# VectorE's stages over four steps, and late weight pieces in halves on three semaphores

## The chip, the cores and the metric

The kernel runs on one core of a Trainium2 chip. The metric is the device time of one execution in microseconds. The engines are TensorE (PE in the rows; PEld is its weight load), VectorE (DVE), ScalarE (ACT), GpSimd (POOL) and SyncE (SP), whose queue sends nearly all transfers. An instruction counter that engines raise and wait for is called a semaphore.

## What is computed

Three layers follow each other: a delta-rule attention over 4 batches, 8 heads, 768 tokens and head dimension 48; a soft mixture of 8 experts; a feed-forward layer. All is float32.

```
# attention: a state of 48 x 48 for each batch and head
k_n = k / (norm(k) + 1e-6)
for t in range(768):
    y[t] = q[t] @ state
    state = state + beta[t] * outer(k_n[t], v[t] - k_n[t] @ state)
# x: [3072, 384], from y
# mixture: softmax over tokens, 8 experts x 4 slots, softmax over slots
slot_input = softmax(x @ phi, axis=0).T @ x
slot_out[e] = relu(slot_input[e] @ w1[e]) @ w2[e]      # w1: 384 x 1024, w2: 1024 x 384
x = softmax(x @ phi, axis=1) @ slot_out
# feed-forward
out = leaky(x @ w_in) @ w_out
```

## The kernel before

**Tiles and steps.** The attention cuts the tokens into 24 tiles of 32 (NTILE), and four batches times 32 tokens fill the 128 partitions. Step g of the loop deals with tile g. TensorE multiplies the keys and queries of tile g with the state (`old_values`, L451, and `old_outputs`), turns queries of a tile ten ahead (`turned_queries`), multiplies the residual with the tile's inverse (`new_values`, L500), forms the change of the state (`state_change`, L533), the outputs, and the scores of a tile ahead. VectorE forms the residual (`resid`, L936: values minus old values) and adds the change to the state (L956, four instructions). ScalarE copies the new values `u` (L739) between L500 and L533. So L451, the residual, L500, the copy, L533 and the state add make a loop that goes once around in each step.

**The inverse.** Each tile needs the inverse of a 32 x 32 triangle. VectorE makes it for four tiles (a batch m, GROUP = 4) at a time, in stages that lie over the steps before: `unpack` (a 32 x 32 block transpose of 128 x 1024 into `lower`), `norms` (ten small instructions, L844 to L865, of which each waits for the one before, then `scaled`), 15 solve steps of two instructions each (a product, L878, and a subtraction, L881, each of 30 to 128 elements a partition), `back_turned` (a transpose of 128 x 1024 into `inv_t`) and `back_tok` (one of 128 x 512 into `inv_tok`). `batch_at(g, n)` is true in step 4m - n. A stage stands either ahead of the state add of its step or behind it; behind it means ahead of the next residual. All of it is on VectorE's one queue, in program order.

**GpSimd** scales the values (L407), makes `first_half` from `inv_tok`, `whole_t` from `inv_t` and `bridge` from the grams (L395), and masks the scores `m_ring` (L424, 128 x 512). It sets `inv` to zero once for each batch, after both transposes of the batch before.

**SP's queue.** In each step it sends keys and queries of a tile 12 ahead (until step 11) and values of a tile 3 ahead. Three pieces of `w1[4]` go in early steps. From step 14 on the other weight pieces go, in `paced`: there are two semaphores in turn, and a piece waits until the last one on its semaphore has landed, so two are in flight at most. A piece of the first layer is 128 x 1024 (512 KB). They wait for `y_full` (outputs of the step before) and, from step 16 on, also for `dS_full`, that is for L533 of the step itself. The places are ones that the attention gives free. The last paced ones are parts of the second layer: `w2[0]` and the rest of `w2[1]`. Then `w2[3]`, the rest of `w2[2]` and `w2[4]` go whole (1.5 MB for an expert), and `w2[5]` to `w2[7]` when TensorE has ended the hidden product of the first four experts (L1324), whose weights they overwrite. TensorE waits for `w1` ahead of L1324, for the first four of `w2` ahead of L1343 of group 0, and for the last four ahead of L1343 of group 1. Behind them come `w_in` and `w_out` in pieces of 768 KB.

The feed-forward layer (from about 327 us on) runs in the code of `feed_forward_phase`, which the change leaves alone.

## Time and profile before

The median of three runs is 570.15 us (566.23 to 573.25). The profiled execution took 566.07 us, of which 564.2 us are its span, from the first to the last instruction.

| | value |
|---|---|
| median of 3 runs | 570.15 us |
| profiled execution | 566.07 us, span 564.2 us |
| mean granted TensorE clock | 0.933 of 2.4 GHz |
| TensorE busy | 508.8 us (90%) |
| VectorE busy | 338.0 us (60%) |
| ScalarE busy | 273.8 us (49%) |
| GpSimd busy | 143.1 us (25%) |
| chain that ended last | PE 73%, DVE 13%, issue 5%, DMA 4% |
| read from memory | 45.91 MB |

The profile's slices cut the span into 40 parts of 14.1 us. The digits are tenths of busy time; PEclk is the granted clock in tenths, and GB/s what the transfers moved:

```profile
## 2 busy tenths in 40 slices
PE   7889989979978887798995997999999999999997
PEld 4578867868867776687522357999999999999997
DVE  2898768567676767543552148565565655655653
ACT  4875757647646524242311073454454544544542
POOL 9944353433443524540000324000000000000000
PEclk9987999979979959976989898999999999999999
DMA  9943334364331235656799910010010010100101
GB/s 147 167 74 62 64 69 79 84 138 73 54 56 31 57 98 152 171 185 210 228 331 374 380 44 2 1 57 0 0 56 0 12 43 0 56 0 0 56 1 56
```

The attention takes slices 0 to 18, the mixture about 19 to 22, and the feed-forward layer the rest.

### The profile page before, as it was taken

The numbers are of one execution on the slowest core, as the hardware profiler recorded it, in microseconds if no ns is written. First come the engines' busy times: TensorE is split into PE (matmuls) and PEld (weight loads), VectorE is DVE, ScalarE is ACT, GpSimd is POOL, SyncE is SP. The second block draws the span as 40 slices with busy tenths as digits, with TensorE's granted clock in tenths as the row PEclk, the third lists the DMA queues.
The fourth block names the chain that finished last, engine by engine and source line by source line (L and its number), as shares of the span: only waits on it lengthen the run. The fifth ranks groups of instructions, "written<-read, shape, count | busy, mean of one in ns | idle before, by whom it ended". The sixth has DMA issues, their size and how long they took to land.

```text
span 564.2 us, 19792 instructions
## 1 busy us (share of the span) xinstructions
PE 508.8 (90%) x8282; PEld 438.2 (78%) x8282; DVE 338.0 (60%) x676; ACT 273.8 (49%) x614; POOL 143.1 (25%) x202
## 2 busy tenths in 40 slices
PE   7889989979978887798995997999999999999997
PEld 4578867868867776687522357999999999999997
DVE  2898768567676767543552148565565655655653
ACT  4875757647646524242311073454454544544542
POOL 9944353433443524540000324000000000000000
PEclk9987999979979959976989898999999999999999
DMA  9943334364331235656799910010010010100101
GB/s 147 167 74 62 64 69 79 84 138 73 54 56 31 57 98 152 171 185 210 228 331 374 380 44 2 1 57 0 0 56 0 12 43 0 56 0 0 56 1 56
DMA packets 91243, 51.74 MB, mean 92 GB/s; under 512 B 72577, under 2 KB 86049, under 8 KB 91169
## 3 DMA queue, kind: packets, MB, share of 16 engines
q1 hardware_dynamic: 87296, 48.47, 33.2%
q0 software_dynamic: 1152, 1.59, 1.5%
q10 hardware_dynamic: 2720, 0.59, 0.7%
q8 instruction: 59, 0.97, 0.7%
q14 instruction: 16, 0.12, 0.1%
HBM read 45.91 MB, written 4.72 MB: 90 GB/s over the span
## 4 chain that ended last, share of the span: by engine, by line
PE 73%; DVE 13%; issue 5%; DMA 4%; ACT 2%; SPq 1%; POOL 1%; DVEq 0%; ACTq 0%; POOLq 0%
PE turned L1491 6%; PE turned L1489 6%; PE turned L1490 6%; PE deep L533 5%; PE deep L1474 4%; PE turned L559 3%; PE mixed L1489 3%; PE mixed L1490 3%; PE kept L1491 3%; PE mixed L1491 3%; PE kept L1490 3%; PE kept L1489 3%; DVE state L956 3%; DMA w<-in_moe_w_dram 3%; PE mixed L500 3%
## 5 line engine op out<-in xcount | busy, mean ns | idle before, releaser
L1532 DVE TENSOR_TENSOR g_full<-leaked,deep 128x512 f32<-128x512 f32 x96 | 66.0, 688 | 91.2 <-ACT leaked L1507 90.7
L1507 ACT ACTIVATE leaked<-deep 128x512 f32<-128x512 f32 x96 | 57.4, 599 | 106.0 <-PE deep L1474 106.0
L956 DVE TENSOR_TENSOR state<-state,deep 64x384 f32<-64x384 f32 x92 | 50.8, 552 | 50.1 <-PE deep L533 47.9
L1537 DVE TENSOR_TENSOR g_lo<-g_full,g_hi 128x512 fp32r<-128x512 f32 x96 | 70.9, 738 | 0.2
L1489 PE MATMUL turned<-w_hi,g_hi 128*128 128x384 f32 x192 | 64.4, 336 | 0.0
L1491 PE MATMUL turned<-w_hi,g_lo 128*128 128x384 f32 x192 | 64.3, 335 | 0.0
L1490 PE MATMUL turned<-w_lo,g_hi 128*128 128x384 f32 x192 | 64.3, 335 | 0.0
L1512 ACT CAST g_hi<-g_full 128x512 fp32r<-128x512 f32 x96 | 58.8, 612 | 3.6 <-DVE g_full L1532 3.6
L500 PE MATMUL mixed<-resid,whole_t 64*64 64x48 f32 x736 | 29.5, 231 | 20.5 <-DVE resid L936 17.7
L500 PEld LDWEIGHTS mixed<-resid,whole_t 64*64 64x64 f32 x736 | 26.6, 147 | 25.4 <-issue 25.4
L1474 PE MATMUL deep<-c_stack,m_stack 128*128 (+1 forms) x96 | 38.0, 399 | 0.0
L1489 PE MATMUL mixed<-w_hi,g_hi 128*128 128x384 f32 x96 | 32.8, 342 | 4.7 <-DVE g_lo L1537 4.7
L533 PE MATMUL deep<-u,k_raw 32*128 32x96 f32 x736 | 31.3, 312 | 5.8 <-ACT u L739 4.0
L1489 PEld LDWEIGHTS turned<-w_hi,g_hi 128*128 128x128 f32 x192 | 36.3, 189 | 0.0
L1490 PEld LDWEIGHTS turned<-w_lo,g_hi 128*128 128x128 f32 x192 | 36.3, 189 | 0.0
L1491 PEld LDWEIGHTS turned<-w_hi,g_lo 128*128 128x128 f32 x192 | 36.2, 188 | 0.0
L395 POOL TENSOR_TENSOR bridge<-gram,constants 128x256 f32<-128x256 f32 x24 | 15.0, 623 | 83.3 <-PE turned L475 83.2
L813 ACT COPY x_all<-kept 128x384 f32<-128x384 f32 x24 | 11.5, 479 | 49.8 <-PE kept L539 49.8
L739 ACT COPY u<-mixed 128x384 f32<-128x384 f32 x24 | 11.5, 479 | 48.0 <-PE mixed L500 48.0
L533 PEld LDWEIGHTS deep<-u,k_raw 32*128 32x128 f32 x736 | 27.0, 216 | 10.0 <-ACT u L739 5.2
L539 PE MATMUL kept<-u,m_ring 64*64 64x48 f32 x768 | 33.1, 240 | 0.9 <-issue 0.9
L261 ACT COPY gram<-deep 32x256 f32<-32x256 f32 x88 | 32.0, 363 | 3.2 <-PE deep L578 1.9
(208 smaller groups left out, 1200.4 us busy)
## 6 DMA issues: line engine op xcount, KB each, us to landing
w<-in_moe_w_dram SPq DMA_DIRECT2D x24, 512.0 KB, 4.4
w<-in_moe_w_dram SPq DMA_DIRECT2D x5, 1536.0 KB, 14.0
v_raw<-in_v_dram SPq DMA_DIRECT2D x96, 48.0 KB, 2.1
out_dram<-out_sb SPq DMA_DIRECT2D x24, 192.0 KB, 1.9
k_raw<-in_k_dram SPq DMA_DIRECT2D x88, 48.0 KB, 3.1
w<-in_moe_w_dram SPq DMA_DIRECT2D x6, 576.0 KB, 5.1
w_in_sb<-in_moe_w_in_dram SPq DMA_DIRECT2D x4, 768.0 KB, 12.7
w_out_sb<-in_moe_w_out_dram SPq DMA_DIRECT2D x4, 768.0 KB, 12.8
```

The lines of the kernel that those rows point to most:

```text
L500: return nc.tensor.matmul(mixed[half(c), own_heads(h)], whole_t[g % 2][half(c), h].rearrange("p b c -> p (b c)"), values[half(c), h, :], s ...
L533: last = nc.tensor.matmul(deep[:, b, two_heads(p)], k_raw[part(b), g % RING_K, 2 * p:2 * p + 2, :].rearrange("p r d -> p (r d)"), u[g % 2] ...
L539: return nc.tensor.matmul(kept[half(c), own_heads(h)], m_ring[half(c), mt(g), h, :], u[g % 2][half(c), h, :], start=(g == 0 and h == 0), s ...
L956: nc.vector.tensor_tensor(own, own, gain[:, :, :, par, :], ALU.add).then_inc(state_ready, 1)
L1474: nc.tensor.matmul(h_ps[k % SLOTS][:], m_stack[:, k * P:(k + 1) * P], c_stack[:, bass.ts(t, GT)], start=True, stop=True).then_inc(h_done, 1)
L1489: nc.tensor.matmul(out_ps[i][:, 0:DM], hi, w_hi[k // HALF_KF][:, k % HALF_KF, :], start=(k == 0), stop=False)
L1490: nc.tensor.matmul(out_ps[i][:, 0:DM], hi, w_lo[k // HALF_KF][:, k % HALF_KF, :], start=False, stop=False)
L1491: last = nc.tensor.matmul(out_ps[i][:, 0:DM], lo, w_hi[k // HALF_KF][:, k % HALF_KF, :], start=False, stop=(k == KF - 1))
L1507: nc.scalar.mul(leaked[k % 2][:], h_ps[k % SLOTS][:], LEAK).then_inc(scaled_done, 1)
L1512: nc.scalar.copy(g_hi[slot][:], g_full[(k - 1) % 2][:]).then_inc(hi_done, 1)
L1532: nc.vector.tensor_tensor(g_full[k % 2][:], leaked[k % 2][:], h_ps[k % SLOTS][:], ALU.max).then_inc(max_done, 1)
L1537: nc.vector.tensor_tensor(g_lo[slot][:], g_full[(k - 1) % 2][:], g_hi[slot][:].bitcast(F32), ALU.subtract).then_inc(lo_done, 1)
```

## The change

**VectorE.** The stages of a batch are dealt anew. In steps 4m-5, 4m-4, 4m-3, 4m-2 and 4m-1 there stood before (ahead of the state add | behind it): unpack | norms and scaling; solve steps 0-3 | 4-6; 7-10 | 11-14; back_turned | back_tok; nothing. Now: unpack | nothing; norms | scaling and solve steps 0-1; 2-7 | 8-10; 11-14 | back_turned; back_tok (with the next batch's unpack) | nothing.

**Pieces.** `paced` sends each piece as two halves of 64 partitions, on three semaphores in turn, so up to three halves are in flight. From step 16 on pieces no longer wait for `dS_full`. `w2[0]` and the rest of `w2[1]` go whole and without pacing, on `w2_loaded[0]`.

```
-    piece_loaded = [sem(f"piece_loaded{i}") for i in range(2)]
+    piece_loaded = [sem(f"piece_loaded{i}") for i in range(3)]
...
         def paced(load, e, f):
-            i = sum(sent) % 2
-            if sent[i]:
-                sp.wait_ge(piece_loaded[i], 16 * sent[i])
-            load(e, f, piece_loaded[i])
-            sent[i] += 1
+            for r in range(2):
+                i = sum(sent) % len(sent)
+                if sent[i]:
+                    sp.wait_ge(piece_loaded[i], 16 * sent[i])
+                load(e, f, piece_loaded[i], half(r))
+                sent[i] += 1
...
-            if g >= 16:
-                sp.wait_ge(dS_full, min(g + 1, NTILE - 1) if g < 23 else NTILE - 1)
...
-        for f in (slice(0, 3), slice(3, 6), slice(6, 8)):
-            paced(part_of_second, 0, f)
+        all_sent.extend(sent)
+        load_expert(sp, w2_sb[0], w2, 0, w2_loaded[0])
         sp.wait_ge(u_full, NTILE)
-        for f in (slice(2, 5), slice(5, 8)):
-            paced(part_of_second, 1, f)
-        all_sent.extend(sent)
+        load_piece(sp, w2_sb[1], w2, 1, slice(2, 8), w2_loaded[0])
...
+            if (m := batch_at(g, BACK - 1)) is not None:
+                back_tok(m)
             if (m := batch_at(g, UNPACK)) is not None:
                 unpack(m)
             if (m := batch_at(g, SOLVE_A)) is not None:
-                solve_steps(m, 0, 4)
+                norms(m)
             if (m := batch_at(g, SOLVE_B)) is not None:
-                solve_steps(m, 7, 11)
+                solve_steps(m, 2, 8)
             if (m := batch_at(g, BACK)) is not None:
-                back_turned(m)
+                solve_steps(m, 11, HALF - 1)
...
-            if (m := batch_at(g, UNPACK)) is not None:
-                norms(m)
             if (m := batch_at(g, SOLVE_A)) is not None:
-                solve_steps(m, 4, 7)
+                scale_lower(m)
+                solve_steps(m, 0, 2)
             if (m := batch_at(g, SOLVE_B)) is not None:
-                solve_steps(m, 11, HALF - 1)
+                solve_steps(m, 8, 11)
             if (m := batch_at(g, BACK)) is not None:
-                back_tok(m)
+                back_turned(m)
```

VectorE's queue before, from the transpose `inv_tok` of step 6 to the residual of step 8 (`resid_105` and `resid_104` are the two buffers of the residual, `lower` the unpacked grams, `small` the norms):

```order
L893 STREAM_TRANSPOSE inv_tok<-inv 128x16x32
L936 TENSOR_TENSOR resid_105<-v_raw,mixed 128x384
L835 STREAM_TRANSPOSE lower<-gram_90 128x1024
L956 TENSOR_TENSOR state<-state,deep 64x8x48 x4
L844 TENSOR_SCALAR small<-small 128x32
L846 RECIPROCAL small<-small 128x32
L848 TENSOR_TENSOR small<-lower,small 128x32
L850 TENSOR_TENSOR small<-small 128x32
L852 TENSOR_SCALAR small<-small 128x32
```

The same place after the change (all line numbers of this part of the file are smaller by 1 or 3, or larger by 1), from the state add of step 6 to the norms in step 8:

```order
L957 TENSOR_TENSOR state<-state,deep 64x8x48 x4
L887 STREAM_TRANSPOSE inv_t_94<-inv 128x32x32
L935 TENSOR_TENSOR resid_105<-v_raw,mixed 128x384
L892 STREAM_TRANSPOSE inv_tok<-inv 128x16x32
L832 STREAM_TRANSPOSE lower<-gram_90 128x1024
L957 TENSOR_TENSOR state<-state,deep 64x8x48 x4
L935 TENSOR_TENSOR resid_104<-v_raw,mixed 128x384
L841 TENSOR_SCALAR small<-small 128x32
L843 RECIPROCAL small<-small 128x32
L845 TENSOR_TENSOR small<-lower,small 128x32
```

The norms moved from between a state add and a residual to behind that residual; the transpose into `inv_t` moved between a state add and a residual, and the one into `inv_tok` behind that residual.

SP's queue before, from the pieces of step 23 to the last of the second layer (`w_7_68` and `w_6_67` are first-layer weights of experts 7 and 6, `w_0_69` to `w_7_76` the second layer of experts 0 to 7):

```order
L37 DMA w_7_68<-in_moe_w_dram 128x1024 [waits first_ready,piece_loaded0,dS_full,y_full]
L37 DMA w_6_67<-in_moe_w_dram 128x1024 [waits piece_loaded1]
L37 DMA w_0_69<-in_moe_w_dram 128x3x384 [waits piece_loaded0,early_ready,join_full]
L37 DMA w_0_69<-in_moe_w_dram 128x3x384 [waits piece_loaded1]
L37 DMA w_0_69<-in_moe_w_dram 128x2x384 [waits piece_loaded0]
L37 DMA w_1_70<-in_moe_w_dram 128x3x384 [waits piece_loaded1,u_full]
L37 DMA w_1_70<-in_moe_w_dram 128x3x384 [waits piece_loaded0]
L32 DMA w_3_72<-in_moe_w_dram 128x8x384
L37 DMA w_2_71<-in_moe_w_dram 128x3x384 [waits y_full]
L32 DMA w_4_73<-in_moe_w_dram 128x8x384 [waits logits_kept,turn_full]
L32 DMA w_5_74<-in_moe_w_dram 128x8x384 [waits h_full]
```

The same stretch now:

```order
L37 DMA w_7_68<-in_moe_w_dram 64x1024 [waits piece_loaded2,first_ready,y_full]
L37 DMA w_7_68<-in_moe_w_dram 64x1024 [waits piece_loaded0]
L37 DMA w_6_67<-in_moe_w_dram 64x1024 [waits piece_loaded1]
L37 DMA w_6_67<-in_moe_w_dram 64x1024 [waits piece_loaded2]
L32 DMA w_0_69<-in_moe_w_dram 128x8x384 [waits early_ready,join_full]
L37 DMA w_1_70<-in_moe_w_dram 128x6x384 [waits u_full]
L32 DMA w_3_72<-in_moe_w_dram 128x8x384
L37 DMA w_2_71<-in_moe_w_dram 128x3x384 [waits y_full]
L32 DMA w_4_73<-in_moe_w_dram 128x8x384 [waits logits_kept,turn_full]
L32 DMA w_5_74<-in_moe_w_dram 128x8x384 [waits h_full]
```

The pieces of the first layer became halves and lost `dS_full`; five paced parts of the second layer became two loads that wait for no landing.

## Rows read from the trace of the kernel before

**Rows 1.** Timeline, VectorE: start and length in us; in brackets idle time before, releaser.
```profile
97.36 1.96 DVE L888 STREAM_TRANSPOSE inv_t<-inv 128x1024 f32<-128x1024 f32 x1
...
104.51 1.12 DVE L893 STREAM_TRANSPOSE inv_tok<-inv 128x512 f32<-128x512 f32 x1
...
110.80 2.30 DVE L956 TENSOR_TENSOR state<-state,deep 64x384 f32<-64x384 f32 x4 [1.91 <-PE deep L533]
113.78 0.18 DVE L844 TENSOR_SCALAR small<-small 128x32 f32<-128x32 f32 x1 [0.68 <-ACT small L769]
...
117.39 0.68 DVE L867 TENSOR_TENSOR scaled<-lower,small 128x512 f32<-128x512 f32 x1
118.11 0.55 DVE L936 TENSOR_TENSOR resid<-v_raw,mixed 128x384 f32<-128x384 f32 x1
```

**Rows 2.** Timeline, TensorE: L451 of step 8, L500 of steps 4, 8, 12, 16.
```profile
79.75 0.22 PE L500 MATMUL mixed<-resid,whole_t 64*64 64x48 f32 x1 [2.37 <-DVE resid L936]
...
113.36 0.87 PE L451 MATMUL mixed<-state,kq_t 128*32 128x96 f32 x32
...
119.02 0.22 PE L500 MATMUL mixed<-resid,whole_t 64*64 64x48 f32 x1 [3.55 <-DVE resid L936]
...
159.67 0.22 PE L500 MATMUL mixed<-resid,whole_t 64*64 64x48 f32 x1 [2.52 <-DVE resid L936]
...
198.96 0.31 PE L500 MATMUL mixed<-resid,whole_t 64*64 64x48 f32 x1 [3.15 <-DVE resid L936]
```

**Rows 3.** Windows: us, busy PE, PEld, DVE, ACT, POOL, granted clock, DMA share, GB/s.
```profile
120.00:127.00 7.00, 7.00 (x121) 6.11 (x112) 3.63 (x8) 2.28 (x7) 3.59 (x6) 0.51 0.51 122
...
161.00:171.00 10.00, 10.00 (x185) 8.74 (x188) 5.09 (x13) 4.84 (x14) 4.02 (x6) 0.51 0.14 25
...
199.00:212.00 13.00, 12.43 (x297) 11.37 (x297) 8.47 (x25) 3.01 (x9) 4.01 (x6) 0.50 0.38 109
225.00:239.00 14.00, 10.82 (x425) 9.36 (x413) 7.04 (x13) 4.44 (x13) 7.72 (x12) 1.00 0.65 187
239.00:246.00 7.00, 6.41 (x104) 5.65 (x108) 1.85 (x5) 2.01 (x6) 1.43 (x3) 0.54 0.70 227
```

**Rows 4.** Timeline, TensorE at the experts' second layer, group 1.
```profile
311.00 4.61 PE L1343 MATMUL turned<-w,hiddenT 128*32 128x384 f32 x32 [7.42 <-DMA w<-in_moe_w_dram]
...
316.01 2.79 PE L1343 MATMUL turned<-w,hiddenT 128*32 128x384 f32 x32
```

**Rows 5.** The chain that ended last: start, length, what (turned outputs follow step 22's outputs).
```profile
260.61 1.42 PE turned L559 x6
...
294.38 16.58 DMA w<-in_moe_w_dram
```

**Rows 6.** Windows at the mixture, columns as in Rows 3.
```profile
280.00:285.00 5.00, 4.65 (x29) 1.89 (x32) 3.62 (x8) 0.00 (x0) 0.00 (x0) 0.56 0.67 189
...
305.00:310.00 5.00, 0.00 (x0) 0.00 (x0) 0.00 (x0) 0.00 (x0) 0.00 (x0) 0.79 1.07 374
```

**Rows 7.** Timeline, VectorE in steps 0, 9 and 17.
```profile
42.98 1.21 DVE L878 TENSOR_TENSOR product<-scaled,inv 128x96 f32<-128x96 f32 x1
...
129.03 0.55 DVE L936 TENSOR_TENSOR resid<-v_raw,mixed 128x384 f32<-128x384 f32 x1
...
133.57 2.30 DVE L956 TENSOR_TENSOR state<-state,deep 64x384 f32<-64x384 f32 x4 [1.26 <-PE deep L533]
...
206.93 0.29 DVE L878 TENSOR_TENSOR product<-scaled,inv 128x120 f32<-128x120 f32 x1
```

**Rows 8.** Timeline, GpSimd: the masking of step 0, the bridge of step 9.
```profile
42.80 1.27 POOL L424 TENSOR_TENSOR m_ring<-m_ring,constants 128x512 f32<-128x512 f32 x1
...
131.52 0.67 POOL L395 TENSOR_TENSOR bridge<-gram,constants 128x256 f32<-128x256 f32 x1 [4.05 <-PE turned L475]
```

**Rows 9.** Waits of SP's queue, 225 to 300 us: us in total, times, longest.
```profile
SPq L294 <- PE deep L533: 13.8, 4, 6.9
```

**Rows 10.** Transfers of the page: count, KB each, median us to landing.
```profile
v_raw<-in_v_dram SPq DMA_DIRECT2D x96, 48.0 KB, 2.1
```

**Rows 11.** Line 37's transfers, 258 to 265 us, four whole pieces.
```profile
DMA to landing us min/median/max: 3.6/3.9/4.5
```

More of the change, by code:

```diff
@@ L32, in load_expert, with load_piece @@
     eng.dma_start(dst[:], w[e].rearrange("(f p) n -> p f n", p=P)).then_inc(sem, 16)
-def load_piece(eng, dst, w, e, f, sem):
-    eng.dma_start(dst[:, f], w[e].rearrange("(f p) n -> p f n", p=P)[:, f]).then_inc(sem, 16)
+def load_piece(eng, dst, w, e, f, sem, rows=slice(0, P)):
+    eng.dma_start(dst[rows, f], w[e].rearrange("(f p) n -> p f n", p=P)[rows, f]).then_inc(sem, 16)
 def weighted_tiles(nc, into, tiles, weights, x):
@@ L281, in on_sync, with piece, part_of_second @@
         w2_sb, w2_loaded = persistent["w2_sb"], persistent["w2_loaded"]
-        def piece(e, f, sem=w1_loaded[1]):
-            load_piece(sp, w1_sb[e], w1, e, f, sem)
-        def part_of_second(e, f, sem):
-            load_piece(sp, w2_sb[e], w2, e, f, sem)
-        sent = [0, 0]
-        def paced(load, e, f):
-            i = sum(sent) % 2
-            if sent[i]:
-                sp.wait_ge(piece_loaded[i], 16 * sent[i])
-            load(e, f, piece_loaded[i])
-            sent[i] += 1
+        def piece(e, f, sem=w1_loaded[1], rows=slice(0, P)):
+            load_piece(sp, w1_sb[e], w1, e, f, sem, rows)
+        def part_of_second(e, f, sem, rows):
+            load_piece(sp, w2_sb[e], w2, e, f, sem, rows)
+        sent = [0] * len(piece_loaded)
+        def paced(load, e, f):
+            for r in range(2):
[4 more added lines that the diff above has]
+                sent[i] += 1
         for t in (0, 2, *range(GROUP, LEAD + 1)):
@@ L865, in norms, with scale_lower @@
             nc.vector.tensor_copy(diagonal(inv), small[:, 8, :]).then_inc(solve, 1)
+        def scale_lower(m):
             own = small[:, 8, :].rearrange("p (r i) -> p r i", r=2).unsqueeze(3).to_broadcast([P, 2, HALF, HALF])
@@ L1353, in on_tensor @@
         pe.wait_ge(w1_loaded[1], 16 * KD)
-        for i in range(2):
+        for i in range(3):
             pe.wait_ge(handed["piece_loaded"][i], 16 * handed["first_layer_sent"][i])
@@ L1362, in on_tensor @@
             turned_c(n)
-        for i in range(2):
+        for i in range(3):
             pe.wait_ge(handed["piece_loaded"][i], 16 * handed["all_sent"][i])
-        pe.wait_ge(w2_loaded[0], 2 * 16)
+        pe.wait_ge(w2_loaded[0], 4 * 16)
         pe.wait_ge(hT_read, 2)
```

## Prediction

> **What bounds the kernel now.** I read the page's slices first: TensorE is busy nine tenths of the span, and from slice 24 on it never lets up, so the last 220 us are TensorE's own and the change does not touch them. Then I lined up, for each of the 24 steps of the attention, the end of the old-values product (L451), the residual on VectorE (L936), the first new-values product (L500), the state product (L533) and the state add (L956). This is one loop: L451, residual, L500, copy on ScalarE, L533, state add, and again L451. Where all engines are on time, a step takes some 8 us: 4.0 from the residual's end to the state add, 2.3 for the add, 1.2 until the next residual and 0.6 for it [rows 1, 2, 7]. Two things make it longer. First, VectorE runs the inverse of the next four tiles in the loop's gaps, and where a block does not fit, the residual is late. The worst block is the chain of small norms behind the state add: the add of step 7 ends at 113.10, the chain starts at 113.78, and the residual follows at 118.11, though its product L451 had ended at 114.23 [rows 1, 2]. TensorE stands still before L500 for 2.37, 3.55, 2.52 and 3.15 us in steps 4, 8, 12 and 16, 11.6 us in all [rows 2]. Second, after the three longest of these the granted clock falls to half, 0.50 to 0.51 of 2.4 GHz, for 7, 10 and 13 us [rows 3]. The stall of 2.37 us at 79.75 was followed by no fall.
>
> The other place is the end of the mixture: TensorE waits 7.42 us, until 311.00, for the second group of the experts' second layer, and the first product after it takes 4.61 us where the same one takes 2.79 us behind it [rows 4]. The last of these loads was issued at 294.38 and landed 16.58 us later [rows 5]: it lay behind others in a queue that moved 374 GB/s, while in 280 to 285 us the transfers had moved 189 GB/s [rows 6]. So work that could have been moved before 285 us is moved after it.
>
> **VectorE's part, for each batch of four tiles.** The norms move ahead of the state add of the next step; the scaling and two solve steps follow that add. Steps 2 to 7 stand ahead of the add one step later, 8 to 10 behind it; 11 to 14 ahead of the next add, the big transpose behind it; the smaller transpose and the unpacking share the gap after that. No instruction is added or dropped.
>
> The room ahead of a state add: in step 9 the residual ends at 129.59 and the add starts at 133.57, so 4.0 us [rows 7]. The room behind it: the add of step 7 ends at 113.10, L451 at 114.23, and the residual could start 1.2 us after the add [rows 1, 2].
> - Behind the unpacking's add there is nothing any more: the four stalls go, -11.6 us. ScalarE's copies then end some 0.3 us late in three of them: +0.9.
> - Norms ahead of the add: 3.6 us as they ran at 113.78 to 117.39 [rows 1], in 4.0. Taken as 0.
> - Scaling and two solve steps behind the add: 0.7 us for the scaling (117.39 to 118.11 [rows 1]) and four instructions of at most 0.32 us with their gap [rows 7] (these short ones nearer 0.23): 1.7 us against 1.2, late 0.5. TensorE itself needs 0.2 of it, since it has queries to turn. With what steps 1 and 5 lost before, net +0.6.
> - Six solve steps ahead of the add, where four stood: twelve instructions of up to 0.32 us [rows 7], 3.7 us. Alone they just fit. But GpSimd builds the bridge and then masks the scores in this gap, from 1.9 us behind the residual on (131.52 against 129.59 [rows 7, 8]). The one row that shows a solve step beside the masking took 1.21 us, from 42.98 to 44.18, while the masking ran 42.80 to 44.07 [rows 7, 8]; the same kind takes 0.29 us alone. So one instruction is held by the bridge (+0.4) and the next by the masking (+0.9 to 1.0). The add comes at 4.9 to 5.0 us behind the residual instead of 4.0: +1.0 in four steps, and by my estimate 1.7 in step 17, where L533 follows the copy sooner: +5.7.
> - Steps 8 to 10 behind the add: six instructions, 1.9 us, where eight shorter ones took 2.1: 0.
> - The big transpose behind the add: 1.96 us [rows 1], against 1.2 of room: late 0.8, of which 0.2 is hidden in the three steps with queries to turn. Five steps: +3.4.
> - The small transpose with the unpacking (a transpose as large as the one of 1.96 us) ahead of the add: 3.1 us in 4.0. 0.
>
> Sum: -11.6 + 0.9 + 0.6 + 5.7 + 3.4 = -1.0. The redealing by itself is close to nothing: one hole of 3 us becomes three of 0.5 to 1.2. If GpSimd holds nothing up, it is -6.7; if the value scaling holds a third instruction (+0.5 each) and the norms are held for the masking too (+1), it is about +7.
>
> *The Trainium skill, SBUF — State Buffer, "Who interferes with whom", says that a tensor_tensor of VectorE with both inputs in SBUF shares a port with GpSimd, and that the loser waits for the whole instruction. The 1.21 us row agrees.*
>
> **The clock** decides more than the sum. In the three stretches at half clock TensorE was busy 7.00, 10.00 and 12.43 us [rows 3]; at full clock that is half, so they hold at most 14.7 us. The longest hole would now be 1.7 us, shorter than the one of 2.37 us without a fall. Against it: the clock also fell at 239 us, after 14 us in which TensorE was busy 10.82 [rows 3] and no hole was long. I take about half, -7; the bounds are 0 and -14.7.
>
> **The pieces.** Sent as their step begins, they lose the wait for the state product, on which the queue stood 13.8 us in 225 to 300 us [rows 9]. What a half costs no row shows. Below: a 48 KB load lands in 2.1 us [rows 10]; above: a whole piece, 3.6 to 4.5 us, median 3.9 [rows 11]. With two whole ones in flight a piece took 1.95 us; with three halves it is 1.4 to 3.0 us. I take 3.3 us for a half, 2.2 us for a piece. The last two pieces of the first layer then wait only for step 22's outputs, over by 260.61 [rows 5], and for the five of step 22 ahead of them, sent from about 252 on (a step earlier): 252 + 7 x 2.2 = 267. Then all that is left of the first group and expert 4, 6.5 MB, is sent unpaced, and at 374 GB/s [rows 6] lands by 285, within the hidden product's time. Experts 5 to 7 still wait for the hidden product; the first was issued 4.4 us or more ahead of 294.38, at about 290 (an estimate); 4.7 MB by the same rate are 12.6 us, with the 2.1 us of a small load: 304.6 where it was 311.0. TensorE is there at 303.6 [rows 4]. -6.4 us; and with a hole of 1.0 us its first product should take 2.8 for 4.6 us, -1.8: 8.2 together. With 3.0 us a piece the backlog ends at 293 and the gain is 4.4 alone. All of it shifts with the attention, so the two gains add. Behind these pieces on SP's queue stand the value loads of three tiles on; six halves cost it some 5 us of a step of 8, and a value load has two steps to land. What hides the earlier sending is slack on SP; if it were gone, each us would reach the residual through GpSimd's scaling.
>
> *The Trainium skill speaks against the halves: DMA: Bandwidth & Descriptors, "Rules for kernel authors", says that two transfers to disjoint halves of the partitions serialize and one of 128 should be used; SBUF — State Buffer, "Door 1: The DMA port swizzle", gives 64 partitions eight of sixteen ports, 218 GB/s by its figures. By this a half takes as long in flight as a whole piece, which is the third rival below. No row here shows it.*
>
> **Sum.** 566.1 (span 564.2 and 1.9 around it) - 1.0 - 7 - 8.2 = 549.9 us for an execution like the profiled one. The median of the runs shown is 4.1 us above that one; by spread within them I add 3: 553.
>
> **Rivals.**
> - *The stalls go and the clock holds throughout.* For it: in 50 to 230 us every fall follows a stall above 2.5 us. Against: the fall at 239. 566.1 - 1.0 - 14.7 - 8.2 + 3 = 545, and 539.5 if GpSimd also holds nothing up.
> - *Only the weights gain.* Held instructions give back what the norms gave, and the clock falls as often as now: 566.1 + 3 - 8.2 + 3 = 564. For it: the 1.21 us row.
> - *Halves as slow as whole pieces*: a half lands in 4.5 us, so 3.0 us a piece. The attention gains, the end only 4.4: 557. For it: a 48 KB load already takes 2.1 us [rows 10], so a landing hardly goes by its bytes.
> - *The pacing decides nothing*, since hidden product and queue end together: the wait of 7.42 us stays: 561.
> - *Slower.* One mechanism: the state add in steps 1, 5, 9, 13 and 17 held up by GpSimd. The gains elsewhere (11.6 and 8.2, less 4.9 given back) are 14.9 without the clock, so it must come 3.0 us late in each of the five; at 5 us late the kernel takes 579. It has twelve instructions there, of which I can see three held.
>
> **How the numbers follow.** Forecast 0.42; clock holds 0.20; only the weights 0.16; slow halves 0.10; pacing decides nothing 0.07; slower 0.05. From 543 to 564 lie the forecast, the halves, the pacing and half of each neighbour: 8 in 10. Within 2% of 570.15 (about what a measurement of this kernel can tell from no change) ends at 558.7 us. Faster by over 2%: 0.36 of the forecast, 0.20, 0.06 of the halves, 0.04 of the rest: 0.66. Slower by over 2%: 0.03. Within: 0.31.
>
> **What would show it.** Idle time before L500 in steps 4, 8, 12, 16 under 0.6 us; a state add in steps 1, 5, 9, 13, 17 that starts about 1 us after L533's end, with solve instructions of 1.2 us beside the masking; residuals 0.8 us late in steps 3, 7, 11, 15, 19; no clock at half in 110 to 200 us; halves that land in 3.3 us; nothing but experts 5 to 7 in flight when the hidden product ends, and a wait of about 1 us before L1343's second group. I am wrong if the clock still falls three times, if a half takes over 4.5 us, or if that wait stays above 4 us.

## The result, and the profile after

| | before | after |
|---|---|---|
| median of 26 runs each | 572.03 us | 560.17 us (554.67 to 567.99) |
| ratio, with its 95% interval | 1 | 0.989 (0.985 to 0.993) |
| profiled execution, span | 564.2 us | 556.3 us |
| mean granted TensorE clock of it | 0.933 | 0.951 |
| TensorE busy | 508.8 us | 496.6 us |
| VectorE busy | 338.0 us | 342.8 us |
| chain that ended last: PE, DVE, DMA | 73, 13, 4% | 61, 16, 12% |

Executions of one kernel fall into faster and slower ones by their clock: in this document each ratio compares the faster ones alone, each median is over all, and the traces of three experiments (whole pieces three in flight, six halves, old deal with whole pieces) are of slower ones.

The kernel became faster by 1.1% (0.7 to 1.5%), where 3% was forecast (553 against 570.15). The forecast's sum missed in two places with opposite signs: the attention gained more than its terms, and the weights, which should have brought 8.2 us, brought none, and the trace shows time lost there.

The page of the changed kernel: clock and rates in slices of 13.9 us, the new-values product, which was L500 and is L497 now, and the weights' transfers:

```profile
PEclk9986999999999969999596998999999999999999
GB/s 146 168 77 62 55 81 66 102 145 74 66 59 56 87 123 152 153 191 184 299 373 377 281 0 2 1 58 0 0 57 0 45 11 0 57 0 0 57 1 57
...
L497 PE MATMUL mixed<-resid,whole_t 64*64 64x48 f32 x736 | 27.9, 223 | 11.7 <-DVE resid L935 8.5
...
w<-in_moe_w_dram SPq DMA_DIRECT2D x42, 256.0 KB, 4.2
```

In the kernel before, the line of that product read 17.7 us of waiting for the residual:

```profile
L500 PE MATMUL mixed<-resid,whole_t 64*64 64x48 f32 x736 | 29.5, 231 | 20.5 <-DVE resid L936 17.7
```

It reads 8.5 now, and the PEclk digits 9 reach without a break from slice 4 to slice 13. The other news is the last line: a half of 256 KB took 4.2 us to land (the median of 42). The same line of the page before, for whole pieces, reads 4.4:

```profile
w<-in_moe_w_dram SPq DMA_DIRECT2D x24, 512.0 KB, 4.4
```

So half the bytes took nearly the whole time.

Windows of the attention, up to step 23's old-values product, first of the kernel before, then of the changed one (columns as in rows 3):

```profile
50.00:262.00 212.00, 181.85 (x5671) 158.49 (x5662) 139.87 (x313) 112.62 (x305) 88.81 (x130) 0.90 0.42 98
```

```profile
50.00:246.00 196.00, 169.24 (x5690) 146.88 (x5683) 148.47 (x323) 112.30 (x302) 89.61 (x130) 0.97 0.46 97
```

The same work took 16.0 us less. TensorE's busy time in it fell by 181.85 - 169.24 = 12.6 us at nearly equal counts of products (5671 and 5690), while the granted clock rose from 0.90 to 0.97: that part is the clock's. The other 3.4 us are idle time.

Then the mixture. Timeline of TensorE in the kernel before (its quadrant sum, the last small product ahead of the hidden one, and the first hidden product; the wait of 7.42 us follows in [rows 4]):

```profile
279.44 1.75 PE L1316 MATMUL kept<-quad_sum,gathered 128*128 128x32 f32 x12 [0.81 <-DVE quad_sum L1148]
281.55 5.35 PE L1324 MATMUL deep<-w,slot_inT 128*32 128x512 f32 x24 [0.35 <-DVE slot_inT L1152]
```

The same stretch of the changed kernel (L1324 is L1325, L1343 is L1344):

```profile
261.50 1.52 PE L1317 MATMUL kept<-quad_sum,gathered 128*128 128x32 f32 x12 [0.81 <-DVE quad_sum L1149]
270.75 5.35 PE L1325 MATMUL deep<-w,slot_inT 128*32 128x512 f32 x24 [7.73 <-DMA w<-in_moe_w_dram]
...
301.79 5.35 PE L1344 MATMUL turned<-w,hiddenT 128*32 128x384 f32 x32 [9.01 <-DMA w<-in_moe_w_dram]
```

TensorE arrives at the quadrant sum 17.9 us earlier. From there to the experts' second group it took 31.6 us before (279.44 to 311.00) and takes 40.3 now (261.50 to 301.79): 8.7 us are given back. A hole of 7.73 us stands before the hidden product where 0.35 us stood, and the hole of 7.42 us, which should have shrunk to 1, is 9.01. Behind it another 1.3 us go (253.2 us to the end before, 254.5 now). -17.9 + 8.7 + 1.3 = -7.9, the difference of the spans.

What TensorE waits for at 270.75 stands in the chain that ended last (start, length, what):

```profile
219.30 5.71 DMA w<-in_moe_w_dram
...
229.30 4.31 DMA w<-in_moe_w_dram
...
266.46 4.16 DMA w<-in_moe_w_dram
...
270.75 5.35 PE deep L1325 x24
```

From 219.30 to 270.62 us little but paced weight halves is in this chain (3.5 us of SP's own from 225 to 229 aside), each issued when one three back has landed. From 229.30 to 266.46 28 halves were issued, so 27 intervals in 37.16 us: 1.38 us for one, 2.75 us for a piece (six of the halves were smaller, of 192 or 288 KB). The attention's end no longer sets when the hidden product begins: the queue of halves does.

### The profile page after: what moved, and what is told of

Same layout as the page of the kernel before. It is cut to its first block, busy times and chain, and to the rows that moved or that the text cites. A ratio compares the mean times of both kernels' runs of the same rounds, so it can differ in the third digit from the quotient of the medians.

```text
span 556.3 us, 19809 instructions
## 1 busy us (share of the span) xinstructions
PE 496.6 (89%) x8282; PEld 425.9 (77%) x8282; DVE 342.8 (62%) x676; ACT 274.0 (49%) x614; POOL 144.3 (26%) x202
## 4 chain that ended last, share of the span: by engine, by line
PE 61%; DVE 16%; DMA 12%; issue 4%; SPq 3%; POOL 2%; ACT 1%; DVEq 0%; POOLq 0%
DMA w<-in_moe_w_dram 11%; PE turned L1491 6%; PE turned L1492 6%; PE turned L1490 6%; DVE state L957 4%; PE deep L1475 4%; DVE product L877 4%; PE mixed L1490 3%; DVE inv L880 3%; PE mixed L1491 3%; PE kept L1491 3%; PE mixed L1492 3%; PE kept L1492 3%; PE kept L1490 3%; PE deep L530 3%
## 5 line engine op out<-in xcount | busy, mean ns | idle before, releaser
L497 PE MATMUL mixed<-resid,whole_t 64*64 64x48 f32 x736 | 27.9, 223 | 11.7 <-DVE resid L935 8.5
L497 PEld LDWEIGHTS mixed<-resid,whole_t 64*64 64x64 f32 x736 | 25.1, 138 | 16.3 <-issue 16.0
L575 PE MATMUL deep<-kq_t 48*64 48x128 f32 (+1 forms) x896 | 30.2, 273 | 4.4 <-DVE state L957 2.7
L1491 PE MATMUL mixed<-w_lo,g_hi 128*128 128x384 f32 x96 | 33.0, 344 | 0.0
L530 PE MATMUL deep<-u,k_raw 32*128 32x96 f32 x736 | 28.1, 292 | 5.3 <-ACT u L736 4.0
L880 DVE TENSOR_TENSOR inv<-inv,product 128x30 f32<-128x30 f32 (+7 forms) x90 | 30.4, 338 | 3.1
L1492 PE MATMUL mixed<-w_hi,g_lo 128*128 128x384 f32 x96 | 32.3, 336 | 0.0
## 6 DMA issues: line engine op xcount, KB each, us to landing
w_in_sb<-in_moe_w_in_dram SPq DMA_DIRECT2D x4, 768.0 KB, 12.6
w_out_sb<-in_moe_w_out_dram SPq DMA_DIRECT2D x4, 768.0 KB, 12.6
```

Of the source, the lines that this page charges most:

```text
L497: return nc.tensor.matmul(mixed[half(c), own_heads(h)], whole_t[g % 2][half(c), h].rearrange("p b c -> p (b c)"), values[half(c), h, :], s ...
L530: last = nc.tensor.matmul(deep[:, b, two_heads(p)], k_raw[part(b), g % RING_K, 2 * p:2 * p + 2, :].rearrange("p r d -> p (r d)"), u[g % 2] ...
L880: nc.vector.tensor_tensor(below, below, tmp, ALU.subtract).then_inc(solve, 1)
L1491: nc.tensor.matmul(out_ps[i][:, 0:DM], hi, w_lo[k // HALF_KF][:, k % HALF_KF, :], start=False, stop=False)
L1492: last = nc.tensor.matmul(out_ps[i][:, 0:DM], lo, w_hi[k // HALF_KF][:, k % HALF_KF, :], start=False, stop=(k == KF - 1))
```

## The experiments

The ratios are to the kernel before, run beside each kernel on the same chip. Two kernels have no ratio; there the medians are compared.

| kernel | median us | of before | ratio (95%) |
|---|---|---|---|
| VectorE's deal alone | 556.1 | 570.7 | 0.982 (0.971 to 0.993) |
| pieces alone | 571.2 | 570.7 | 1.005 (1.000 to 1.010) |
| deal, whole pieces, two in flight | 552.3 | 570.7 | 0.976 (0.968 to 0.983) |
| deal, whole pieces, three in flight | 552.7 | 570.7 | none |
| deal, halves, six in flight | 558.6 | 572.6 | none |
| changed kernel, masking held | 557.6 | 572.6 | 0.979 (0.972 to 0.987) |
| old deal, whole pieces sent early | 568.0 | 570.0 | 0.982 (0.973 to 0.992) |
| deal, two whole, masking held | 550.2 | 572.6 | 0.956 (0.948 to 0.965) |
| deal, three whole, masking held | 551.4 | 570.0 | 0.966 (0.960 to 0.971) |
| deal, whole unpaced, masking held | 552.6 | 572.6 | 0.962 (0.955 to 0.970) |

### One part at a time

VectorE's deal of the changed kernel with the pieces, waits and semaphores of the kernel before.

> VectorE's stages dealt anew, and the pieces as before the change (whole, two semaphores, waiting for the state product, the second layer paced). Theory: it is the deal that ends the attention earlier, so the last product before the hidden one (12 small products of L1316) starts near 262 us instead of 279.4, with at most one fall of the clock between 60 and 250 us; whole pieces at 2.0 to 2.1 us each bring the first layer by 262, so the hole before L1324 stays under 2 us; a backlog of the second layer is left, so the hole before group 1's L1343 stays at 6 to 8 us. Span 545 to 550 us, ratio to before 0.97. Rival (the earlier sending is what frees the attention): start near 279, span above 560.

It ran 556.1 us, against 560.2 of the whole change. The intervals of the two ratios overlap (0.971 to 0.993 and 0.985 to 0.993), so that it is the faster of the two is not shown; but the pieces did not add their 8.2 us to it. Timeline, TensorE:

```profile
268.72 1.52 PE L1320 MATMUL kept<-quad_sum,gathered 128*128 128x32 f32 x12 [0.81 <-DVE quad_sum L1152]
270.60 0.64 PE L1328 MATMUL deep<-w,slot_inT 128*32 128x512 f32 x4 [0.35 <-DVE slot_inT L1156]
...
302.65 4.58 PE L1347 MATMUL turned<-w,hiddenT 128*32 128x384 f32 x32 [11.32 <-DMA w<-in_moe_w_dram]
```

There is no hole before the hidden product (one of 1.51 us stands before the first group of the second layer), and the one before the second group is 11.32 us. It grew from 7.42 with the attention's end 10.7 us earlier: TensorE was ready for it at 291.33 instead of 303.58, 12.3 us earlier, and the last load came only 8.4 us earlier (302.65 against 311.00).

The other half of the change: the pieces as changed, VectorE as before.

```
-            if g >= 16:
-                sp.wait_ge(dS_full, ...)
...
+            for r in range(2):
+                i = sum(sent) % len(sent)
...
+                load(e, f, piece_loaded[i], half(r))
```

> VectorE's stages as before, the pieces as in the change (halves, three semaphores, sent as the step begins, the last parts unpaced). Theory: the attention ends near 279 us as before, the halves bring the first layer by 272, which is early enough there, the second layer is in by 289, and the hole before group 1's L1343 shrinks from 7.4 to about 1 us. Span 556 to 559 us, ratio 0.985. Rival (halves take what they give): hole of 7 us stays, span 564.

The ratio is 1.005 (1.000 to 1.010), by which it is some 3 us slower than before; the plain medians are 0.5 us apart. My sum had 8.2 us of gain, and none came. Timeline, TensorE:

```profile
286.48 5.35 PE L1321 MATMUL deep<-w,slot_inT 128*32 128x512 f32 x24 [3.23 <-DMA w<-in_moe_w_dram]
...
317.68 2.79 PE L1340 MATMUL turned<-w,hiddenT 128*32 128x384 f32 x16 [9.18 <-DMA w<-in_moe_w_dram]
```

Even with the old, late end of the attention (281.73 here) the halves are behind it: a new hole of 3.23 us, and the old one grown to 9.18. So these holes are the pieces' own and need no faster attention to show.

### Is it the halves, or the early sending?

The changed kernel with whole pieces of 128 partitions, nothing else changed, on three semaphores and on two.

```
-            for r in range(2):
...
-                load(e, f, piece_loaded[i], half(r))
+            load(e, f, piece_loaded[i], slice(0, P))
```

> The changed kernel with whole pieces of 128 partitions in place of halves, still three in flight; nothing else differs. Theory (the pace of the halves, 2.65 us a piece, makes the first layer late once the attention is 18 us shorter): three whole pieces in flight go at about 1.5 us each, the hole before L1325 (7.7 us) goes to under 1, the backlog is gone when the hidden product ends, the hole before group 1's L1344 (9.0 us) goes to 1 or 2. Span 540 to 545 us, ratio 0.955. Rival (the transfers are at the memory's rate there, not at the pace's): both holes stay within 2 us of what they are, span 554 to 557.

> The changed kernel with whole pieces on two semaphores. Theory: 2.0 to 2.1 us a piece; the first layer in by 259 us, the second by 277, so the hole before L1325 is gone and the one before group 1's L1344 is 3 to 5 us. Span 542 to 547 us, ratio 0.96. Rival (what is in flight doesn't matter, 512 KB twice being the same as three times 256 KB within a third): holes as with the halves, span 554 to 557.

Both ran at 552 to 553 us, 8 less than with halves, and the ratio with two in flight (0.968 to 0.983) lies clear of the changed kernel's (0.985 to 0.993). Windows of the stretch in which the pieces have their pace, first the changed kernel:

```profile
229.00:266.00 37.00, 30.05 (x751) 23.82 (x751) 20.75 (x49) 15.96 (x39) 7.19 (x13) 0.96 0.73 185
```

whole pieces, two in flight:

```profile
229.00:260.00 31.00, 27.05 (x678) 23.18 (x675) 14.26 (x26) 12.65 (x32) 7.78 (x14) 0.83 0.76 237
```

whole pieces, three in flight:

```profile
229.00:252.50 23.50, 20.16 (x641) 18.05 (x644) 9.96 (x17) 10.99 (x29) 9.34 (x14) 0.85 0.78 254
```

The last number is the rate: 185, 237 and 254 GB/s. It is bound by the bytes in flight and the landing time. Three halves hold 0.79 MB (three times 262,144 bytes), which over 4.2 us is 187 GB/s; two whole pieces hold 1.05 MB, and over 4.4 us that is 238. For three whole pieces (1.57 MB over 5.0 us) it would be 315, and the trace has 254. There the queue also waits for the attention to free the places, and three are not always in flight. So bytes in flight over landing time is the most that a paced queue moves, and no more than that.

The last first-layer piece landed at 260.7 us with two whole in flight, where the halves took until 270.6. Timeline, TensorE, with two whole:

```profile
268.33 2.78 PE L1324 MATMUL deep<-w,slot_inT 128*32 128x512 f32 x24 [0.35 <-DVE slot_inT L1152]
...
291.92 5.35 PE L1343 MATMUL turned<-w,hiddenT 128*32 128x384 f32 x32 [4.43 <-DMA w<-in_moe_w_dram]
```

The first hole is gone and the second halved. This execution's attention ended later than the changed kernel's (the quadrant sum began at 266.46 and not at 261.50), but its first layer, in at 260.7, would have been in time for that one too.

To see whether the halves fail by their bytes in flight or in themselves, six of them were let out at once (`range(3)` to `range(6)`).

> The changed kernel with six semaphores for the halves, so six halves (1.5 MB) may be in flight instead of three (0.75 MB). Theory (a transfer of 256 KB takes the 4.2 us of one of 512 KB since most of it is not bytes, and only what is in flight sets the pace): the halves then go at 1.5 us a piece or less, the first layer lands by 262 us, the hole before L1325 is under 1 us, the one before group 1's L1344 3 us, span 546 to 550 as with three whole pieces. Rival (a half of the partitions is moved at half the rate whatever is in flight): 2.4 us or more a piece, landings stretch to 7 or 8 us, the hole before L1325 stays above 5 us, span above 554.

The page's lines of the transfers, six halves in flight, and then three whole pieces:

```profile
w<-in_moe_w_dram SPq DMA_DIRECT2D x42, 256.0 KB, 6.0
```

```profile
w<-in_moe_w_dram SPq DMA_DIRECT2D x24, 512.0 KB, 5.0
```

Six halves and three wholes are the same bytes, and the halves need 6.0 us where the wholes need 5.0. The pace did rise: the last fourteen halves of the paced part landed 1.04 us apart, 1.39 in the changed kernel. The holes closed too (0.35 and 3.05 us), but this execution can't show why, since its attention ended late. Timeline, TensorE:

```profile
282.99 1.52 PE L1317 MATMUL kept<-quad_sum,gathered 128*128 128x32 f32 x12 [0.81 <-DVE quad_sum L1149]
```

That is 21.5 us later than in the changed kernel, and the last half of the first layer landed at 269.7, only 0.9 us earlier. The window, from 229 to 266 us, shows that the halves have a price of their own:

```profile
229.00:266.00 37.00, 29.99 (x835) 26.24 (x835) 13.91 (x26) 13.68 (x36) 10.69 (x18) 0.78 0.98 217
```

The DMA engines are 0.98 busy for 217 GB/s, where three whole pieces move 254 at 0.78 in their paced part. By share over rate a byte in halves costs (0.98 / 217) / (0.78 / 254) = 1.47 times as much DMA time; with three halves against two wholes up to 260 us it is (0.73 / 185) / (0.76 / 237) = 1.23. All transfers of these windows are in the sum, and nearly all of their bytes are weights. Whether it is the 64 partitions or the smaller size that costs so much was not separated: a piece of 256 KB over all 128 partitions was not run. The median of the kernel with six halves, 558.6 us, is little better than that of the changed kernel, since its attention ended late in the trace; why that attention was slow, whether by chance of the clock or by the transfers, is open.

The last of this group takes the deal away and keeps the early sending: VectorE as before, whole pieces on two semaphores.

> VectorE's stages as in the kernel before; the late pieces sent as their step begins, unpaced from expert 0's second layer on, but whole (128 partitions) on two semaphores. It takes the halves out of the run in which the pieces changed alone (571.2 us, 1.005 of before). Theory 'the halves are the loss' (a half of 256 KB was in flight 4.2 us like a whole piece of 512 KB, so three halves carry less than two whole ones): the first-layer pieces are all landed by about 265 us instead of 286, the hidden product starts without a hole, the wait before the experts' second group falls from 7.4 to about 3 us, and its first product to 2.8: 5 to 7 us less than before, ratio 0.988 to 0.992. Theory 'the early sending is the loss' (transfers that begin with their step delay value loads or the attention): ratio 1.00 to 1.01 with whole pieces too, and the attention ends later than 279.4 us.

The ratio is 0.982 (0.973 to 0.992), against 1.005 (1.000 to 1.010) with halves under the same deal. It rests on two of the six runs, which spread from 557.8 to 570.5 us; the plain median is 2 us under that of before. Timeline, TensorE:

```profile
287.19 1.52 PE L1312 MATMUL kept<-quad_sum,gathered 128*128 128x32 f32 x12 [0.81 <-DVE quad_sum L1144]
289.06 2.78 PE L1320 MATMUL deep<-w,slot_inT 128*32 128x512 f32 x24 [0.35 <-DVE slot_inT L1148]
...
314.38 4.00 PE L1339 MATMUL turned<-w,hiddenT 128*32 128x384 f32 x28 [6.16 <-DMA w<-in_moe_w_dram]
```

The hole before the hidden product is gone. The first layer was in at 284.2, against 286.4 with halves, though the attention that frees its places ended 5.5 us later. So of two kernels that send early under the old deal, the one with halves is the slower by these figures. What early sending itself gains stays open: the second hole is 6.16 us where about 3 were expected, and the attention ended later than 279.4, which was the sign of the rival that early sending holds it up. This execution had a mean clock of 0.921, and the trace doesn't tell whether the clock or the transfers made its attention late.

### What holds the state add

The changed kernel's VectorE at the end of the solve steps and at the state add in step 9:

```profile
128.68 1.25 DVE L877 TENSOR_TENSOR product<-scaled,inv 128x126 f32<-128x126 f32 x1
...
130.82 2.29 DVE L957 TENSOR_TENSOR state<-state,deep 64x384 f32<-64x384 f32 x4
```

GpSimd in the same step:

```profile
128.47 1.31 POOL L421 TENSOR_TENSOR m_ring<-m_ring,constants 128x512 f32<-128x512 f32 x1
```

The solve instruction beside the masking takes 1.25 us, the same kind otherwise 0.29 us, and the add starts 1.0 us after its product's end at 129.82. In steps 1, 5, 9, 13 and 17 it is late by 2.24, 1.35, 1.01, 2.00 and 1.33 us. To show the cause, the masking is made to wait for the state product, so it falls into VectorE's add:

```
+                if g >= 0:
+                    pool.wait_ge(dS_full, g + 1)
```

> The changed kernel with one wait more: GpSimd masks the scores of the next tile only when L530 of the step has ended (the outputs need them a step later). Theory (the masking holds one solve instruction for 1.2 us in steps 1, 5, 9, 13, 17): no solve instruction of 1.2 us beside the masking, the state add starts 0.1 to 0.6 us behind L530 in these steps instead of 1.0 to 2.2, together 5 to 7 us less, and the attention ends that much earlier; as the first layer is paced by the halves, TensorE waits longer before L1325 and the span stays within 3 us of the changed kernel's. Rival (the block is simply too long): the lateness stays.

VectorE and then GpSimd of this kernel, step 9:

```profile
128.88 0.29 DVE L879 TENSOR_TENSOR product<-scaled,inv 128x126 f32<-128x126 f32 x1
...
130.09 2.30 DVE L959 TENSOR_TENSOR state<-state,deep 64x384 f32<-64x384 f32 x4
```

```profile
130.19 1.27 POOL L423 TENSOR_TENSOR m_ring<-m_ring,constants 128x512 f32<-128x512 f32 x1 [1.49 <-PE deep L532]
```

The solve instruction is back to 0.29 us, and the add is late by 1.52 us in steps 1 and 17 and by less than 0.1 elsewhere: 7.9 us became 3.0. That the masking holds the solve instruction is shown. But the gain does not reach TensorE whole: GpSimd's instructions behind the masking came later too, and now lie beside the solve instructions behind the state add. VectorE, step 9:

```profile
132.41 0.72 DVE L879 TENSOR_TENSOR product<-scaled,inv 128x126 f32<-128x126 f32 x1
133.17 0.59 DVE L882 TENSOR_TENSOR inv<-inv,product 128x126 f32<-128x126 f32 x1
```

Both took 0.29 us in the changed kernel. The residual of step 10 came 1.53 us behind its product instead of 1.01, and the page's line of the new-values product reads 10.9 us of waiting for the residual instead of 8.5:

```profile
L499 PE MATMUL mixed<-resid,whole_t 64*64 64x48 f32 x736 | 28.2, 226 | 12.8 <-DVE resid L937 10.9
```

By the medians the masking's move is worth 2.6 us (560.2 to 557.6). The ratios' intervals overlap (0.985 to 0.993 against 0.972 to 0.987), so it is not shown to be worth anything. The trace doesn't decide it: its attention ended 4.9 us later than the changed kernel's (266.40 against 261.50), with the clock at half for some 24 us between 60 and 250 where the changed kernel had 10.

### The parts that help, together

Whole pieces, two in flight, with the masking held; then three in flight, and all of them unpaced.

> The changed kernel with whole pieces on two semaphores and the late masking. Theory: both gains add as long as the first layer is in before the hidden product: attention end 3 to 6 us earlier than with whole pieces alone, the hole before group 1's L1344 5 to 8 us since the second layer is paced by transfers; span 541 to 546, ratio 0.955 to 0.965. Rival (the transfers set the end whatever the attention does): span as with whole pieces alone, 546 to 550.

> The changed kernel with whole pieces on three semaphores and GpSimd's masking held until the state product has been taken up by VectorE's add. Three whole pieces in flight had a median landing of 5.2 us, two 4.4: both came in ahead of the hidden product. Theory 'once the first layer is in by the end of the attention, more in flight brings nothing': the same time as two in flight with this masking (550.2 us, ratio 0.956), within 0.5%, and a wait before the experts' second group of 2 to 3 us. Theory 'the third in flight still helps, since it empties the queue earlier': last first-layer piece landed 1 to 3 us earlier and a wait below 2 us, 1 to 2 us less in all.

> Whole pieces without any wait for a landing (only for the places to be free), and the late masking. Theory (pace, not the memory's rate, makes the weights late): pieces of a step go out at once, the first layer lands by 256 us, the second by 270, holes before L1325 and L1344 both under 2 us unless the value loads behind them on the queue come late; span 536 to 542, ratio 0.95. Rival: value loads and instruction fetches wait behind pieces and the attention is longer by more than what is won; span above 546.

Two in flight gave 550.2 us, ratio 0.956, the lowest median of all kernels, 10 us under the changed one. Three in flight (551.4) and no pace at all (552.6) are within 2.4 us of it, with intervals that overlap: once the first layer has landed ahead of the hidden product, more in flight brings nothing that shows. TensorE's timeline with two in flight:

```profile
271.49 4.01 PE L1326 MATMUL deep<-w,slot_inT 128*32 128x512 f32 x24 [0.35 <-DVE slot_inT L1154]
...
294.67 4.37 PE L1345 MATMUL turned<-w,hiddenT 128*32 128x384 f32 x32 [2.79 <-DMA w<-in_moe_w_dram]
```

A hole stays in all three: 2.79 us here, 3.03 with three in flight, 2.94 unpaced. The chain of the kernel with two whole pieces in flight and the masking as it was shows what such a hole hangs on:

```profile
271.12 2.62 PE turned L1324 x24
...
275.79 16.09 DMA w<-in_moe_w_dram
291.92 5.35 PE turned L1343 x32
```

The last load of the second group is issued when the hidden product has freed its buffer, and it takes 16.09 us to land among the others (16.58 in the kernel before [rows 5]). Pacing the first layer doesn't reach it. A version that frees those buffers earlier wasn't tried.

## Why the prediction was right and wrong

**The step that failed** is in the part on the pieces: "I take 3.3 us for a half, 2.2 us for a piece." A half took 4.2 us and a piece 2.75. This is the term that was mis-sized, and the gain of the whole part hung on it: predicted -8.2 us, measured none alone (ratio 1.005, 1.000 to 1.010), and 10.0 us given back behind the attention in the traces above. The choice lay between a 48 KB load of 2.1 us and a whole piece of 3.9, and I took two thirds of the way up; the truth lay above the upper of the two. The rival "halves as slow as whole pieces" named the cause, but at 0.10 and with a gain of 4.4 us left in it, which was too kind. By its own terms the alternative of 3.0 us a piece also ends the backlog at 252 + 21 + 17.4 = 290.4 and not at 293. Two whole pieces in flight had made 1.95 us a piece by my own working (from four of them; by the page's 4.4 us for all 24 it is 2.2), so the 2.2 of the forecast was no faster than what it replaced, and 2.75 is slower; the gain was to come from the earlier start alone, and a start earlier by less than the pace loses over 21 pieces brings nothing. I never set these two against each other. The view of [rows 9] had two lines more, of waits for landings, which the prediction left out:

```profile
SPq L37 <- DMA w<-in_moe_w_dram: 19.6, 10, 2.9
...
SPq L294 <- DMA w<-in_moe_w_dram: 8.5, 4, 3.0
```

These are 28.1 us, twice the 13.8 us that the change took away: the queue was paced by its landings already.

*The Trainium skill, DMA: Bandwidth & Descriptors, "Rules for kernel authors", says that transfers to two disjoint halves of the partitions serialize and one of 128 should be used. The runs agree with the advice: 4.2 us for a half, 4.4 to 4.6 for a whole with two in flight, and 1.23 to 1.47 times the DMA time for a byte.*

**The second step that failed**: "All of it shifts with the attention, so the two gains add." It does not. The halves are a chain of their own from 219.30 to 270.62, paced by their landings. The first layer was in at 275.1 before and the hidden product began at 281.55, which is 6.5 us of slack; now it is in at 270.6, and TensorE was ready at 263.0. The attention ended 17.9 us earlier and the weights 4.4, so the slack became a hole of 7.73 us. The deal alone shows the same from the other side: its end gained less than its attention, since the second group's hole grew from 7.42 to 11.32 us.

**VectorE's part, -1.0, was right in its mechanism, and its sum by luck.** The stalls went, as forecast: TensorE's waits of over 0.5 us before the new values fell from 19.4 to 10.4 us in all, -9.0, where the terms for them (-11.6 + 0.9 + 0.6 + 3.4) make -6.7. The late state add was predicted as +5.7 and was 7.9. Two misses of 2.2 to 2.3 us cancel. The difference is steps 1 and 13, where the value scaling held the next instruction too (0.81 and 0.98 us for 0.29), which I had in my upper bound and not in the sum. -9.0 + 7.9 = -1.1. The large transpose took 2.00 us, and the residuals of steps 3, 7, 11, 15 and 19 started 0.4 to 1.1 us behind their products, 0.8 in the mean, as forecast. The idle time before the new values in steps 4, 8, 12 and 16 is under 0.5 us, and the solve instruction beside the masking took the 1.2 us of the one row that showed it.

*The Trainium skill, SBUF — State Buffer, "Who interferes with whom", has VectorE wait for GpSimd's whole instruction at their shared port. The moved masking agrees: the same instruction took 0.29 us with GpSimd idle and 1.25 beside the masking.*

**The clock, -7, had the right direction and order of size.** In the profiled execution it gave some 12.6 us in the attention. Over all executions the mean granted clock was 0.922 before (median of 35 runs) and 0.944 after (28 runs). Every kernel with the new deal had a median of 0.938 to 0.952, and both with the old deal and new pieces had 0.927: it goes with the deal and not with the weights. Among the runs of the kernel before, 0.01 more clock went with 3.3 us less time, so 0.022 are some 7 us (an estimate). What was not right is "no clock at half in 110 to 200 us" as a rule. It held in the profiled run but for its last 2 us, while the deal alone fell to half in 170 to 173, 204 to 221, 231 to 238 and 248 to 255 us. The falls became fewer, and they did not go away. That they go by the stalls, which the prediction assumed, is not shown: the deal alone had the shorter waits before the new values (6.7 us of those over 0.5 us, against 10.4 in the changed kernel) and the lower clock (0.92 against 0.97 in 60 to 246 us). The clock was also at half over the new hole of 7.73 us and behind it:

```profile
262.90:276.60 13.70, 5.97 (x30) 1.59 (x33) 7.74 (x14) 0.44 (x1) 0.00 (x0) 0.50 0.91 289
```

There the first hidden product ran 5.35 us. It ran as long in the kernel before, where 280 to 285 us had a granted clock of 0.56 [rows 6]; with whole pieces it took 2.78.

**Of the rivals**, "the clock holds throughout" and "slower" were wrong. "Only the weights gain" gave 564 and is the opposite of what happened: only the attention gained. "Halves as slow as whole pieces" had the cause. "The pacing decides nothing" gave 561, the nearest number, for a wrong reason: the pacing set when the hidden product began. In the traces the attention was forecast at -8.0 us and gave 17.9, the weights were forecast at -8.2 and 10.0 us were lost behind the attention instead: -8 in all for a forecast of -16.2. That the median still lay inside the range of 543 to 564 is luck and no merit.

## What to carry to other kernels

A paced queue moves at most the bytes that are in flight over the time one transfer takes to land. Before cutting a piece, ask what its landing time will be: here pieces of half the size, on half the partitions, took nearly all of a whole one's time. And before a wait is taken out, read the other waits of the same queue, since the next one may take its place. And when a stage is made faster, check what had slack behind it: two gains add only if the second is not a chain of its own with a fixed start.

## What the runs showed of the hardware

- A load of 256 KB to 64 partitions landed in 4.2 us (three in flight), one of 512 KB to 128 in 4.4 to 4.6 (two in flight). With 1.5 MB in flight, six halves took 6.0 us and three wholes 5.0.
- The granted clock followed the deal of the work on VectorE, an engine that was not the bound: 0.022 of mean clock, by estimate some 7 us.
- A VectorE instruction of 0.29 us took 1.25 us beside GpSimd's masking of 1.31 us. Holding the masking back (by 1.7 us in step 9) took 4.9 us of lateness from the state add, and put 0.72 and 0.59 us where 0.29 had stood on two instructions behind it.
